# A short bfloat16 matmul in front of rows of products, a reordered search round, and expert bounds kept in registers

**Profiler page.** How to read it: one execution, slowest core, us unless ns; L and a number is a source line. 1 busy time by engine, 2 the same in 40 slices (tenths; PEclk the granted TensorE clock), 3 DMA queues, 4 the chain that set the end, 5 groups by cost and what they waited for, 6 DMA issues and landing times.

```text
span 1359.1 us, 35269 instructions
## 1 busy us (share of the span) xinstructions
PE 1234.5 (91%) x10332; PEld 1209.6 (89%) x10333; DVE 806.8 (59%) x2524; ACT 555.2 (41%) x1378; POOL 423.9 (31%) x511
## 2 busy tenths in 40 slices
PE   6985444799999999999999999999999999999996
PEld 6885433799999999999999998999999999999996
DVE  7997777857666666676766754443534454343332
ACT  3443222025345434453444432544544455444443
POOL 1002100013443434334343343333333334333333
PEclk9996566579999999999999999999999999999998
DMA  8994100001312222121213131331311331311111
GB/s 243 296 295 160 62 0 0 1 24 35 105 43 97 69 79 96 46 98 47 98 42 105 35 108 52 105 106 46 101 44 42 104 103 40 104 47 40 47 47 40
DMA packets 72453, 110.52 MB, mean 81 GB/s; under 512 B 10446, under 2 KB 57297, under 8 KB 72434
## 3 DMA queue, kind: packets, MB, share of 16 engines
q1 hardware_dynamic: 43090, 54.82, 12.2%
q0 software_dynamic: 18624, 44.60, 11.1%
q10 hardware_dynamic: 10720, 10.88, 2.6%
HBM read 78.34 MB, written 33.37 MB: 82 GB/s over the span
## 4 chain that ended last, share of the span: by engine, by line
PE 74%; DVE 10%; issue 7%; DMA 5%; ACT 1%; ACTq 1%; POOL 1%; DVEq 1%; POOLq 0%; SPq 0%
PE wide L955 29%; PE bank L943 23%; PE wide_a L943 8%; PE bank L934 3%; PE bank L920 3%; DMA rows<-z_rows,idx 3%; PE wide_a L972 2%; DVE state L1131 2%; DVE feed L1118 2%; DVE x_in L1178 1%; PE wide_a L965 1%; PE bank L1006 1%; DVE worse_bf L1171 1%; DVE best L1170 1%; DMA z_rows<-z 1%
## 5 line engine op out<-in xcount | busy, mean ns | idle before, releaser
L1407 DVE SCALAR_TENSOR_TENSOR h_lo<-bank,h_hi 128x256 fp32r<-128x256 f32 x510 | 207.1, 423 | 377.9 <-ACT h_hi L705 367.1
L955 PE MATMUL wide<-w_hi,h_hi 128*128 128x256 f32 x1304 | 369.1, 283 | 0.0
L955 PE MATMUL wide<-w_lo,h_hi 128*128 128x256 f32 x1304 | 361.8, 277 | 0.0
L955 PE MATMUL wide<-w_hi,h_lo 128*128 128x256 f32 x1304 | 361.7, 277 | 0.0
L943 PE MATMUL bank<-x_hi,w_hi 128*128 128x256 f32 x1020 | 291.3, 286 | 7.4 <-DVE h_lo L1407 6.9
L943 PE MATMUL bank<-x_hi,w_lo 128*128 128x256 f32 x1020 | 283.7, 278 | 0.0
L943 PE MATMUL bank<-x_lo,w_hi 128*128 128x256 f32 x1020 | 283.5, 278 | 0.0
L705 ACT ACTIVATE h_hi<-bank 128x256 fp32r<-128x256 f32 x510 | 189.6, 383 | 200.6 <-PE bank L943 174.2
L955 PEld LDWEIGHTS wide<-w_hi,h_lo 128*128 128x128 f32 x1304 | 245.5, 188 | 0.0
L955 PEld LDWEIGHTS wide<-w_lo,h_hi 128*128 128x128 f32 x1304 | 245.5, 188 | 0.0
L955 PEld LDWEIGHTS wide<-w_hi,h_hi 128*128 128x128 f32 x1304 | 245.2, 188 | 0.1
(11 more groups left out here) (225 smaller groups left out, 1992.8 us busy)
## 6 DMA issues: line engine op xcount, KB each, us to landing
w_raw<-in_moe_w_dram SPq DMA_DIRECT2D x32, 1024.0 KB, 7.6
z_rows<-z POOLq DMA_DIRECT2D x40, 260.0 KB, 2.8
f_in<-in_f_logit_dram SPq DMA_DIRECT2D x19, 512.0 KB, 5.4
x_in<-in_x_dram SPq DMA_DIRECT2D x19, 512.0 KB, 6.0
y_rows<-y_tok ACTq DMA_DIRECT2D x19, 512.0 KB, 3.9
rows<-z_rows,idx POOLq DMA_INDIRECT x92
out_dram<-o_rows,token_id POOLq DMA_INDIRECT x90, 2.5
rows<-y_rows,idx POOLq DMA_INDIRECT x82
```

The costliest lines, as they stand in the source:

```text
L955: last = nc.tensor.matmul(z_ps[s][:, 0:D], hs[:, k, s * P:(s + 1) * P], w2_of(w, ws, k), start=(k == 0 and n == 0), stop=(k == FC - 1 and ...
L1407: v.scalar_tensor_tensor(out=h_lo[:, k, :], in0=h_ps[k % HB][:, 0:NB * P], scalar=0.0, in1=h_hi[:, k, :].bitcast(F32), op0=ALU.max, op1=AL ...
```

**Old kernel.**

- time before, median of 3 runs: 1358.51 us (1357.66 to 1361.3)
- the profiled execution: time, span: 1360.7 us, 1359.1 us
- TensorE busy: 1234.5 us (91%), 10332 matmuls
- VectorE, ScalarE, GpSimd busy: 806.8, 555.2, 423.9 us
- from 340 to 850 us: TensorE busy, granted clock: 504.89 of 510 us, 1.00
- from 860 to 1359 us: TensorE busy, granted clock: 476.42 of 499 us, 0.99
- from 190 to 260 us (mostly the search): TensorE, VectorE busy, granted clock: 34.08 and 55.33 of 70 us, 0.60
- rounds of the search: 10

**Reference program.**

```python
for t in range(S):                                  # f, i from sigmoid(f_logit) and lower_bound
    h = f[:, t] * h + i[:, t] * x[:, t]; y[:, t] = h
x = y.reshape(N, D)                                 # N = 10112, D = 256, E = 8, F = 1024
# layer 1
for idx in np.argsort(-(x @ w_gate).flatten()):     # highest (token, expert) pairs first
    if assigned[tok] >= 0 or counts[e] >= N // E: continue
    assigned[tok] = e; counts[e] += 1
out[mask] = np.maximum(x[mask] @ w1[e], 0) @ w2[e]  # mask: the tokens of expert e
# layer 2, on the output of layer 1
e_idx = argmax(x @ w_gate)
out[mask] = gate_w * eom * (np.maximum(x[mask] @ w1[e], 0) @ w2[e])
```

**Patch.** In each search round three steps leave the sequence before the floor is raised (the raised floor is formed from the old floor, the width and the count in one instruction), and the shrinking of the width moves behind the raise and into the start of the next round. In layer 2 ScalarE, VectorE and GpSimd keep the block number and the expert's bounds in registers, and load the next bound within a block instead of two at the start of each expert. TensorE gets a bfloat16 matmul of 16 columns of constants, into the bank that the next product overwrites: in layer 1 ahead of hidden tiles 0, 2, 4 and 7 of a block, in layer 2 ahead of hidden tile 0, and in both ahead of the first row of the way down.

```diff
             return nc.s_assert_within(value, least, most_,
                                       skip_runtime_bounds_check_because="the branch and the shapes bound it")
 
-        def moe_loops(eng, which, body, at_expert=None, piece=None):
-
+        def moe_loops(eng, which, body, name="", at_expert=None, piece=None):
+
+            if which == 2:
+                expert_regs = (eng.alloc_register(name + "_block"),
+                               (eng.alloc_register(name + "_from"), eng.alloc_register(name + "_to")),
+                               eng.alloc_register(name + "_next"))
+                eng.reg_mov(expert_regs[0], 0)
+                eng.reg_mov(expert_regs[1][1], 0)
+                eng.reg_load(expert_regs[2], starts[0:1, 1:2])
 
             with eng.Fori(0, E // 2) as pair:
                 e = pair * 2
...
                         with eng.Fori(0, EB1) as i:
                             body((e + ws) * EB1 + i, ws, lambda: split(i, 2, PIECES // 2))
                     else:
-                        b0 = eng.value_load(starts[0:1, bass.ds(e + ws, 1)], min_val=0, max_val=BLOCKS2)
-                        b1 = eng.value_load(starts[0:1, bass.ds(e + ws + 1, 1)], min_val=1, max_val=BLOCKS2)
-                        if at_expert:
-                            at_expert(e + ws + E, ws)
+                        at, to, after = expert_regs
+                        eng.reg_mov(to[0], to[1])
+                        eng.reg_mov(to[1], after)
+                        b0, b1 = eng.snap(to[0]), eng.snap(to[1])
                         blocks = known(b1 - b0, 1, BLOCKS2)
                         with eng.Fori(0, blocks) as i:
-                            body(known(b0 + i, 0, BLOCKS2 - 1), ws, lambda: split_if(lambda: split(i, 4, PIECES // 4)))
+                            body(eng.snap(at), ws, lambda: split_if(lambda: split(i, 4, PIECES // 4)),
+                                 lambda: eng.reg_load(after, starts[0:1, bass.ds(e + ws + 2, 1)]))
+                            eng.reg_add(at, at, 1)
                         if piece:
                             def rest():
                                 with eng.If(blocks < PIECES // 4):
...
                                           min_val=0, max_val=LISTS - NB)
                     gather(m2, z_rows, z_at[:, bass.ds(col, NB)], D + PAY, b)
 
-            def second(g, ws, split):
+            def second(g, ws, split, load_next):
+                load_next()
                 gather2(g + 2)
 
                 apart(pool, m2["tok"], g + 1)
...
             gather2(0)
             pool.wait_ge(s_list1, 16)
             gather2(1)
-            moe_loops(pool, 2, second)
+            moe_loops(pool, 2, second, "pool")
             total = pool.value_load(starts[0:1, E:E + 1], min_val=1, max_val=BLOCKS2)
             apart(pool, m2["store"], total * (16 * NB))
             apart(pool, m2["gather"], total * (16 * NB) + 32 * NB)
...
             act.dma_start(z_at[:, 0:COLS], lists[:, 0:COLS]).then_inc(s_list0, 16)
             act.dma_start(z_at[:, COLS:LISTS], lists[:, COLS:LISTS]).then_inc(s_list1, 16)
 
-            def second(g, ws, split):
-                hidden(m2, g, range(FC))
+            def second(g, ws, split, load_next):
+                hidden(m2, g, range(0, 4))
+                load_next()
+                hidden(m2, g, range(4, FC))
                 turned(m2, g + 1)
                 split()
                 with act.If(g > 0):
...
             turned(m2, 0)
             act.wait_ge(m2["pay"], 1)
             nc.scalar.copy(pay_cur[:], pay_next[:]).then_inc(m2["cur"], 1)
-            moe_loops(act, 2, second, piece=high_part)
+            moe_loops(act, 2, second, "act", piece=high_part)
 
         @block.tensor
         def _(pe):
...
                         last = nc.tensor.transpose(t_ps[:, o:o + P], rows[:, s, h * P:(h + 1) * P], ident[:])
                 last.then_inc(m["turn"], 1)
 
+            def prime(bank_):
+                nc.tensor.matmul(bank_[:, 0:2 * E], ones_bf[:], ones_bf[:, 0:2 * E], start=True, stop=True)
+
             def hidden(m, g, ws, ks):
                 for k in ks:
 
                     pe.wait_ge(m["hev"], g * FC + (k + 1))
+                    if k == ks[0] and (m is m1 or k == 0):
+                        prime(h_ps[k % HB])
                     for h in range(DH):
                         for n, (w, xs) in enumerate(((w_hi, x_hi), (w_hi, x_lo), (w_lo, x_hi))):
                             last = nc.tensor.matmul(h_ps[k % HB][:, 0:NB * P], w1_of(w, ws, h, k), xs[:, h, :],
...
                 for p, s in tiles:
 
                     pe.wait_ge(m["zev"], g * NB + (p + 1))
+                    if p == 0:
+                        prime(z_ps[s])
                     for k in range(FC):
                         if p == 0 or len(tiles) == 1:
                             pe.wait_ge(m["hev"], g * FC + (k + 1 + HB))
...
             idle_work(28)
             turn_rows(m1, 0)
             idle_work(12)
-            moe_loops(pe, 1, first, weights_in)
+            moe_loops(pe, 1, first, at_expert=weights_in)
             pe.wait_ge(m1["xlo"], BLOCKS1 + 1)
             turn_z(BLOCKS1)
             logits_z(BLOCKS1)
...
             one(v.tensor_copy(floor[:], lo0[:]))
             one(v.tensor_scalar(width[:], hi[:], lo0[:, 0:1], 1.0 / (STEPS + 1), ALU.subtract, ALU.mult))
             one.wait()
-            v.tensor_scalar(rung[:], jcol[:], width[:, 0:1], floor[:, 0:1], ALU.mult, ALU.add).then_inc(s_rung, 1)
-
-            ND = 12
+
+            ND = 13
             s_turn = dve.alloc_register("search_turn")
             s_on = dve.alloc_register("search_on")
             bad = dve.alloc_register("dve_bad")
...
                 ss(v.tensor_reduce(best[:], logits[:], AX_X, ALU.max)).wait()
                 v.tensor_tensor(worse_bf[:], logits[:], best[:, :, None].to_broadcast([P, NTP, E]),
                                 ALU.is_lt).then_inc(s_worse, 1)
+                ss(v.tensor_tensor(width[:], shrink[:], width[:], ALU.mult)).wait()
+                v.tensor_scalar(rung[:], jcol[:], width[:, 0:1], floor[:, 0:1], ALU.mult, ALU.add).then_inc(s_rung, 1)
+                ss(v.tensor_scalar(width_w[:], zero_w[:], width[:, 0:1], None, ALU.add))
                 ss(v.tensor_scalar(tries[:], tries[:], 1.0, None, ALU.add)).wait()
 
                 dve.wait_ge(s_rung, k + 1)
...
                                     ALU.is_lt, ALU.add, accum_out=below[:, j:j + 1]).then_inc(s_below_v, 1)
 
                 dve.wait_ge(s_sum, k * 2 + 1)
-                ss(v.scalar_tensor_tensor(out=met[:], in0=sum_ps[:, 0:STEPS + 1], scalar=1.0, in1=most_below[:],
-                                          op0=ALU.mult, op1=ALU.is_le, accum_out=met_n[:]))
+                ss(v.scalar_tensor_tensor(out=met[:, 1:STEPS + 1], in0=sum_ps[:, 1:STEPS + 1], scalar=1.0,
+                                          in1=most_below[:, 1:STEPS + 1], op0=ALU.mult, op1=ALU.is_le, accum_out=met_n[:]))
                 v.tensor_scalar(surplus[:], sum_ps[:, 0:1], -float(NTP * P - CAP), 0.0, ALU.add,
                                 ALU.min).then_inc(s_surplus, 1)
                 dve.wait_ge(s_sum, k * 2 + 2)
+                ss.wait()
+                ss(v.scalar_tensor_tensor(out=up[:], in0=tot_ps[:, 0:1], scalar=float(NTP * P * E - N), in1=met_n[:],
+                                          op0=ALU.is_equal, op1=ALU.mult)).wait()
+                v.tensor_scalar(floor_w[:], width_w[:], up[:, 0:1], floor[:, 0:1], ALU.mult, ALU.add).then_inc(s_lift, 1)
+
+                ss(v.tensor_tensor(met[:, 0:1], sum_ps[:, 0:1], most_below[:, 0:1], ALU.is_le))
                 ss(v.tensor_scalar(single[:], tot_ps[:, 0:1], float(NTP * P * E - N), None, ALU.is_equal)).wait()
-                ss(v.scalar_tensor_tensor(out=up[:], in0=met_n[:], scalar=-1.0, in1=single[:], op0=ALU.add,
-                                          op1=ALU.mult)).wait()
-                ss(v.scalar_tensor_tensor(out=up[:], in0=up[:], scalar=0.0, in1=width[:], op0=ALU.max,
-                                          op1=ALU.mult)).wait()
-                ss(v.tensor_tensor(floor[:], up[:], floor[:], ALU.add)).wait()
-                v.tensor_scalar(floor_w[:], zero_w[:], floor[:, 0:1], None, ALU.add).then_inc(s_lift, 1)
-
-                ss(v.tensor_scalar(shrink[:], met_n[:], 1.0, float(STEPS), ALU.max, ALU.min))
+                ss(v.scalar_tensor_tensor(out=shrink[:], in0=met_n[:], scalar=STEPS - 0.5, in1=met[:, 0:1],
+                                          op0=ALU.is_lt, op1=ALU.mult))
                 ss(v.scalar_tensor_tensor(out=tries_ok[:], in0=tries[:], scalar=float(SEARCHES), in1=single[:],
                                           op0=ALU.is_lt, op1=ALU.mult)).wait()
+                ss(v.tensor_scalar(shrink[:], shrink[:], 1.0 / STEPS - 1.0, 1.0, ALU.mult, ALU.add))
+                dve.wait_ge(s_lift, k + 1)
```

(19 more changed lines are left out.)

**Forecast.** TensorE was taken to bound both layers, VectorE's short dependent instructions the search. 1358.5 - 6.5 (search) - 6 (bounds) + 2 (short matmuls) gave about 1348 us, leaned to 1346, between 1333 and 1358.

**Effect.** Slower: a run takes 1.1% more time than it did.

| | before | after |
|---|---|---|
| time, median (lowest to highest) | 1358.59 us (1357.66 to 1361.3) | 1372.95 us (1371.92 to 1374.56) |
| ratio to before, with its interval | | 1.0109 [1.009, 1.0128] |
| profiled span | 1359.1 us | 1373.0 us |
| first step of the search to the stage behind it | 112.6 us | 106.4 us |
| layer 1, first product to last | 522.8 us | 537.4 us |

What follows compares the result with a forecast made beforehand.

Steps and rivals of the forecast that it cites:

- give back most of 14: Both layers: rows at the slower pace, about 8 us in layer 2 and 6 us in layer 1, mostly regained.
- The step that failed: Both layers: a row starting behind a bfloat16 matmul seems to take the faster pace, most of 14 us back.
- The price: TensorE's added short matmuls: 0.12 us at each of 85 block starts, 10 us; 0.03 us at some 195 other places, 6 us.
- The search: Search rounds: fewer steps ahead of the raise, the shrinking beside TensorE's transposes; ten rounds at 0.65 us save 6.5 us.
- The loads: Expert bounds: TensorE waits 6.9 us in seven places for VectorE's low part; 6 us of it taken as gone.
- the sum: Whole kernel: 1358.5 - 6.5 (search) - 6 (bounds) + 2 (short matmuls) = about 1348 us.
- The range: Whole kernel: between 1333 and 1358 us, around a forecast of 1346 us.
- the strongest way to be slower: Pace unchanged, short matmuls cost 16 us or more against a smaller gain elsewhere: about 1363 us; chance of slower 0.12.

**Why the prediction was wrong.**

**The main cause of the loss is the short matmul.** Left out of the changed kernel, the time falls from 1372.95 to 1353.3 us; added alone to the kernel before, it raises 1358.3 to 1391.8 us. The prediction had it cost 16 us and give back most of 14.

**The step that failed** was "a row that starts behind a bfloat16 matmul seems to take the faster pace, and I expect most of the 14 us back". A row is a run of products with nothing between them. Two paces do exist, 0.113 and 0.118 us a product, and by the counts of rows at the slower one about 13 us were there to be won (an estimate: 0.0045 us a product). But behind the short matmul at a block start the hidden row of layer 2 (48 products) fell to the slower pace in all 45 blocks, where 24 had run wholly at the faster one before; in layer 1 the first two hidden tiles had the faster pace in 35 of 39 blocks before and in none after. The step rested on a row of six products behind three bfloat16 matmuls, hidden tile 7 of layer 1, and by its distances that row itself ran at the slower pace in the kernel before, in all 39 blocks that show it.

Behind transposes rows did take the faster pace in part, but little came back: hidden tiles 2 and 3 of layer 1 in 31 of 40 blocks, 0.05 us each, 1.5 us; in layer 2 the full rows of the way down from 24 to 30 of 38, 6 x 0.2 = 1.2 us. In layer 1 the way down already ran at it in 36 of 40 blocks before, and hidden tiles 4 to 7 stayed at the slower pace in all blocks, with a short matmul ahead of tile 4 and of tile 7. Nor could the gain be relied on: with the short matmuls alone on the kernel before, the rows of the way down of layer 2 at the faster pace were 8 of 38.

**The price was too low as well.** Behind a group of transposes 0.03 us was forecast and 0.11 came: from the first transpose to the first product 0.47 us pass, with the short matmul between them, and 0.36 passed before. At a block start 0.12 us was forecast for the interruption, and 0.13 came, but the slower pace of the row behind it makes 0.17 us of it in layer 1 (12 products) and 0.34 in layer 2 (48 products). By these distances the places alone come to about 26 us (an estimate: 85 x 0.13 at block starts, 118 x 0.11 behind transposes, 80 x 0.03 behind small matmuls), where 16 were forecast. A block of layer 1 went from 13.01 to 13.42 us, and one of layer 2 that had held the faster pace from 11.34 to 11.77.

**Why a short matmul interrupts at all**: the product behind it starts 0.04 us later, and its successor only 0.20 us after that, in place of two distances of 0.11. With 16 columns of fp32r products in place of bfloat16 constants, at block starts, the price was 12.7 instead of 10.6 us and the rows fell to the slower pace just the same, so the switch of number format is not the reason. The trace shows where the extra 0.09 us lies: in the unbroken stream the next weight load starts within 0.01 us of a product's start, behind the short matmul 0.08 us after it, and the successor follows the start of its own load by 0.12 us, where 0.11 to 0.12 is usual. So the weights of the successor come late; why their load starts late is not shown. The Trainium skill (TensorE: Matmul & The Clock Gate, section on LDWEIGHTS, loading the stationary operand) gives a load of 128 columns about 128/1.2 = 107 ns, an estimate by its formula, nearly the whole distance of 0.113 us between two products here. The records of these loads in the trace last longer, 0.19 us, and overlap, starting as far apart as the products do; it is the trace that the reading above goes by.

**The search came out as forecast, in part by luck.** Ten rounds at 0.65 us, 6.5 us, were forecast; 6.2 came (112.6 to 106.4 us). At the same granted clock of 0.50 a round did fall from 10.9 to 10.2 us, 0.69 us. But that holds for the third to the fifth round alone, 2.1 us in all. From the sixth on the granted clock of the kernel before was higher (0.66 on average, with rounds of 10.48 to 10.28 us), and these five rounds gained 0.7 us together. What made up for it is the first round, 4.2 us shorter, against a second that is 0.7 us longer; the prediction has neither, and their cause is open.

**The loads were right in kind and low in size**: 6 us forecast. The wait of 6.9 us is gone but for 0.5, and that part alone takes 1358.4 to 1349.8 us, 8.6 us. In its trace more rows of layer 2 also ran at the faster pace (32 whole hidden rows for 24, 31 rows of the way down for 24, some 3 us at 0.2 us a row), which the prediction did not have. The search and the loads together, with the tiles at their old addresses and no short matmul, gave 1344.7 us, 13.7 under before, where the prediction had 12.5.

**What the sum left out was the layout.** The search part replaces a tile of 4 bytes a partition by one of 512 and so moves the weights and hidden tiles by 480 bytes. With that move, and without short matmuls, a block of layer 1 takes 13.26 us; with the same instructions and the old addresses 13.01, and the time is 1344.7 instead of 1353.3 us. So the search part alone, which saves 6 us in the search, came out 6 us slower than before. The Trainium skill (SBUF — State Buffer, Operand start alignment) treats the start address of an operand as a matter of legality, and says that its runs timed nothing; here the addresses are worth 8.6 us, and layer 1 alone shows 8.5 (530.6 to 522.1 us). The two causes don't add: with short matmuls a block of layer 1 takes 13.42 us at the new addresses, and 13.45 at the old in the kernel before with nothing but them added. The short matmuls therefore cost 6.8 us in layer 1 at the new addresses (530.6 to 537.4 us), where they bring its way down back to the faster pace, and 16.4 us at the old ones (522.8 to 539.2 us), where it had that pace already; in layer 2 they cost 13.2 us (503.6 to 516.8 us) and 14.5 us (512.8 to 527.3 us).

**The range failed** because it took the pace as at worst unchanged: it ended at 1358 us, and even the strongest way to be slower, 16 us of price and no gain, was put at 1363 us. The case that the added instruction itself moves rows from the faster to the slower pace was not considered.

What stays open: how an address or a break in the stream sets the pace of a row, and which of the moved tiles matters. The changed kernel with short matmuls and the old addresses wasn't tried.

**What to carry to other kernels.**

In a saturated stream of matmuls, price an added one by the distance between starts at the place where it goes in and by the pace of the whole row behind it, and count how many rows can still gain before crediting it with anything. When a change replaces a tile by one of another size, keep the addresses of the others, by allocating the new one last, or the measurement holds the layout as well. Time the parts of a change apart: here two parts together, laid out with care, were 1.0% faster, and the third hid them.

**What the runs showed of the hardware.**

- Products of 128x256 in an unbroken stream at a granted clock of 1.00 have two stable paces, 0.113 and 0.118 us. In the traces of all eleven kernels a change of pace was seen only where something breaks the stream (the slightest, a single distance of 0.133 us between two products beside a register load), and layer 1 repeats the same pattern block after block (13.01 or 13.26 us) for hundreds of microseconds.
- Moving the tiles by 480 bytes changed which of the two layer 1 keeps (530.6 or 522.1 us), with the instructions the same, and left layer 2 alone (503.6 and 503.7 us); one idle matmul more ahead of layer 1 changed nothing (13.26 us a block).
- A matmul of 16 columns in a stream of 256-column ones costs 0.13 us at its place with bfloat16 and 0.12 with fp32r, over and above the pace; the weight load of the second product behind it starts 0.08 us after the first product, where 0.01 us or less is usual.
- The price of the same inserted matmuls was 19.6 us in one kernel and 33.5 in another, since other rows fell to the slower pace.
